# Weight sums moved from GpSimd to VectorE, second-layer operands prepared half a step sooner, and two tail projections spread over the first two fast-product steps

## The diff under test

- GpSimd's `sums` is now issued by VectorE, in the same order and with the same semaphores, as `first_sums(p)` in the plain tiles and `second_sums(u)` in the later steps. GpSimd keeps only the low parts.
- In the plain tiles the sums of set p are made at the step listed in `prep_steps` and split one step later; the list itself changes. SyncE issues the loads and stores of the sets in another order.
- In a second-layer step u, VectorE and ScalarE split the sums of u + 1 in the middle of the step and the raw blocks of u + 2 at its end, where the sums of u + 2 are made too.
- The plain tiles' last two projections, 12 matmuls each, are made in steps v = 0 and v = 1, ahead of product 5; one of them stood before step 0. The copy of their result moves from v = 1 to v = 2, and ScalarE's copy of product 5 comes earlier in v < 3.
- The scratch tiles of the gate are dealt out in another way (`prod0, prod1, prod0, prod1`).

```diff
-        prep_steps = {(0, 10): 0, (0, 12): 1, (0, 14): 2, (1, 0): 3, (1, 2): 4, (1, 4): 5, (1, 6): 6,
+        prep_steps = {(0, 9): 0, (0, 12): 1, (1, 1): 2, (1, 2): 3, (1, 4): 4, (1, 5): 5, (1, 7): 6,
                       (1, 8): 7}
...
+            for p in range(2):
+                load_s(p)
+            for p in range(2):
+                store_slabs(p)
             for p in range(NF1 // 2):
-                load_s(p)
-                store_slabs(p)
-                if p:
-                    store_s(p - 1)
-            store_s(NF1 // 2 - 1)
+                if p + 2 < NF1 // 2:
+                    load_s(p + 2)
+                    store_slabs(p + 2)
+                store_s(p)
...
-            for v in range(1, V1 + NF2):
-                if v <= V1:
-                    low_parts(v - 1, 0)
-                    low_parts(v - 1, 1)
-                if 0 <= v + 1 - V1 < NF2:
-                    second_sums(v + 1 - V1)
-                if v <= V1:
-                    low_parts(v - 1, 2)
-                    low_parts(v - 1, 3)
+            for v in range(1, V1 + 1):
+                for i in range(4):
+                    low_parts(v - 1, i)
...
-            project(NT - 1, NF1 - 2)
...
-                if v == 0:
-                    project(NT - 1, NF1 - 1)
-                else:
+                if v:
                     pe.wait_ge(u2_copied, v)
                     product(7, v - 1, main_b[(v - 1) % 2], False).then_inc(p7_done, 1)
+                if v < 2:
+                    project(NT - 1, NF1 - 2 + v)
...
+            def sums(a11, a12, a21, a22, s1, s2, s3, s4, ready, n):
+                nc.vector.tensor_tensor(s1, a21, a22, ALU.add).then_inc(ready, 1)
+                nc.vector.tensor_tensor(s3, a11, a21, ALU.subtract).then_inc(ready, 1)
+                dve.wait_ge(ready, 4 * n + 1)
+                nc.vector.tensor_tensor(s2, s1, a11, ALU.subtract).then_inc(ready, 1)
+                dve.wait_ge(ready, 4 * n + 3)
+                nc.vector.tensor_tensor(s4, a12, s2, ALU.subtract).then_inc(ready, 1)
+
+            def first_sums(p):
+                dve.wait_ge(s_loaded[p % 2], 16 * (p // 2 + 1))
+                if p >= 2:
+                    dve.wait_ge(s_stored[p % 2], 16 * (p // 2))
...
+            def second_sums(u):
+
+                v = V1 + u
+                dve.wait_ge(ab_loaded, 16 * (u + 1))
+                dve.wait_ge(p4_done, v - WBUF + 1)
+                if u >= WBUF:
+                    dve.wait_ge(op_stored[u % WBUF], 16 * (u // WBUF))
...
                     if (t, f) in prep_steps:
-                        split_s(prep_steps[t, f])
+                        first_sums(prep_steps[t, f])
+                    if (t, f - 1) in prep_steps:
+                        split_s(prep_steps[t, f - 1])
...
-                s = [prod1, prod0, prod0, prod1][i]
+                s = [prod0, prod1, prod0, prod1][i]
...
-                if v == 1:
+                if v == 2:
                     copy_y(NT - 1)
                 if 0 <= u + 1 < NF2:
-                    split_ops(u + 1, 0)
+                    split_ops(u + 1, 1)
...
-                if 0 <= u + 1 < NF2:
-                    split_ops(u + 1, 1)
+                if 0 <= u + 2 < NF2:
+                    split_ops(u + 2, 0)
+                    second_sums(u + 2)
```

More of the change, by code:

```diff
@@ L516, in _ @@
                                         qdec[:, 0:TAIL], ALU.mult).then_inc(q_ready, 1)
[L518 to L543, removed]
             def low_parts(p, i):
@@ L826, in split_w1 @@
                                         ALU.subtract).then_inc(w1_ready, 1)
+            def sums(a11, a12, a21, a22, s1, s2, s3, s4, ready, n):
[9 more added lines that the diff above has]
+                    dve.wait_ge(s_stored[p % 2], 16 * (p // 2))
+                a, o = s_raw[p % 2], s_sum[p % 2]
+                sums(a[:, 0, 0:AW], a[:, 0, AW:], a[:, 1, 0:AW], a[:, 1, AW:],
+                     *[o[:, i * AW:(i + 1) * AW] for i in range(4)], s_sums_ready, p)
+            def second_sums(u):
[4 more added lines that the diff above has]
+                    dve.wait_ge(op_stored[u % WBUF], 16 * (u // WBUF))
+                a11, a12, a22, a21 = [ab_raw[:, i * AW:(i + 1) * AW] for i in range(4)]
+                o = wop_sum[v % WBUF]
+                sums(a11, a12, a21, a22, *[o[:, (3 + i) * AW:(4 + i) * AW] for i in range(4)], sums_ready, u)
             def split_s(p):
@@ L1159, in _ @@
                         round_w1(f + EARLY)
-                    if (t, f) in prep_steps:
-                        round_s(prep_steps[t, f])
+                    if (t, f - 1) in prep_steps:
+                        round_s(prep_steps[t, f - 1])
                     if t == NT - 1 and 9 <= f < 9 + OPS:
@@ L1165, in gate_relu @@
             def gate_relu(p, i):
-                s = [prod1, prod0, prod0, prod1][i]
+                s = [prod0, prod1, prod0, prod1][i]
                 h = [a0[p % 2][:, :], a1[:, :], b1[:, :], main_b[p % 2]][i]
                 act.wait_ge([a0_ready, a1_ready, b1_ready, p4_done][i], p + 1)
-                if p and i < 2:
+                if p and i == 0:
+                    act.wait_ge(g_ready, 4 * p - 1)
+                elif p and i == 1:
                     act.wait_ge(gl1_ready, 4 * p)
                 elif i >= 2:
-                    act.wait_ge(g_ready, 4 * p + 2)
-                    if i == 3:
-                        act.wait_ge(gl1_ready, 4 * p)
+                    act.wait_ge(g_ready, 4 * p + i - 1)
                 nc.scalar.activation(s[:, :], h, ACT.Relu, bias=half[:, 0:1], scale=0.5).then_inc(s_ready, 1)
@@ L1186, in gate_high, with copy_p5 @@
                                      ACT.Copy).then_inc(gh1_ready, 1)
+            def copy_p5(v):
+                if v:
+                    act.wait_ge(b1_ready, v)
+                act.wait_ge(p5_done, v + 1)
+                nc.scalar.activation(p5[:, :], p5_b, ACT.Copy).then_inc(p5_copied, 1)
             def step(v):
@@ L1205, in step @@
                     gate_high(v - 1, 1)
-                if 0 <= u + 1 < NF2:
-                    round_ops(u + 1, 0)
                 if gated_before:
                     gate_relu(v - 1, 2)
+                if v < 3:
+                    copy_p5(v)
+                if gated_before:
                     gate_high(v - 1, 2)
@@ L1219, in step @@
                     nc.scalar.activation(ph[g][:, HALF:], prod1[:, :], ACT.Copy).then_inc(ph1_ready, 1)
-                if v == 1:
+                if 0 <= u + 1 < NF2:
+                    round_ops(u + 1, 1)
+                if v == 2:
                     copy_y(NT - 1)
@@ L1225, in step @@
                     copy_rows(u, 0)
[L1226 to L1230, removed]
+                if 3 <= v < V:
+                    copy_p5(v)
                 if gated_before:
@@ L1236, in step @@
                     nc.scalar.activation(ph[g][:, 0:HALF], prod0[:, :], ACT.Copy).then_inc(ph0_ready, 1)
-                if 0 <= u + 1 < NF2:
-                    round_ops(u + 1, 1)
+                if 0 <= u + 2 < NF2:
+                    round_ops(u + 2, 0)
                 if u > 0:
```

## What the kernel has to compute

```python
scores = scale * q @ k.T                      # 4 x 8 heads, 576 tokens, head size 64
attn   = (scores * Dmat) @ v                  # Dmat = gamma ** (i - j) for i >= j, else 0
x  = attn as (2304, 512)
h  = x @ w_in                                 # 512 x 2048
g  = where(h >= 1, h, where(h <= -1, 0, (h + 1)**2 / 4))
x  = g @ w_out                                # 2048 x 512
a, b = x @ w_a, x @ w_b                       # 512 x 1536 each
out = (a * b) @ w_out2                        # 1536 x 512
```

## Where the time went without the edit

| what | before |
|---|---|
| median of 3 runs | 897.81 us |
| the profiled execution's own time | 899.2 us |
| its span | 897.4 us |
| TensorE busy | 864.2 us (96%), 5520 matmuls |
| VectorE busy | 516.6 us (58%) |
| ScalarE busy | 349.0 us (39%) |
| GpSimd busy | 186.7 us (21%) |
| chain that ended last, by engine | TensorE 80%, VectorE 11%, ScalarE 4% |
| DMA, whole span | 188.35 MB, mean 210 GB/s; the fastest of 40 slices 379 GB/s |
| split of the sums, VectorE `split_ops(u, 1)`, 128x1024, line 843 | 12 times, median 1226 ns, from 437.9 to 583.4 us |
| VectorE pass over 128x384, sources in SBUF, line 997 | 548 ns mean |
| `w_ops<-s_op` store of one first-layer set | 1024.0 KB, 8 times |
| `w_ops<-wop` store of one second-layer set | 1792.0 KB, 12 times |

### One profiled run, no edit

The page is one execution under the profiler, slowest core; times in us unless marked ns, Lnnn a source line. Parts: engine busy times, 40 slices in busy tenths (PEclk is TensorE's granted clock), DMA queues, the critical chain, the costliest instruction groups (busy, mean ns, idle before and its releaser), DMA issues.

```text
span 897.4 us, 14103 instructions
## 1 busy us (share of the span) xinstructions
PE 864.2 (96%) x5520; PEld 825.6 (92%) x5520; DVE 516.6 (58%) x873; ACT 349.0 (39%) x650; POOL 186.7 (21%) x198
## 2 busy tenths in 40 slices
PE   7999999999999999999899888999999999999998
PEld 6989998999899999999899877889999999999996
DVE  4686777674545764446866555674434475434353
ACT  1235664554553443434433444342223242223220
POOL 4652125301422232323452233100000000000000
PEclk9999999999999999999999999999999999999999
DMA  9999179867453644463253744565454755454622
GB/s 354 322 367 360 45 248 379 334 218 294 173 184 125 249 176 168 173 237 139 106 203 161 280 190 159 215 235 211 165 211 164 247 199 211 165 211 164 209 73 70
DMA packets 47665, 188.35 MB, mean 210 GB/s; under 512 B 3568, under 2 KB 16368, under 8 KB 38896
## 3 DMA queue, kind: packets, MB, share of 16 engines
q1 hardware_dynamic: 47456, 187.26, 56.9%
q10 hardware_dynamic: 144, 0.20, 0.1%
HBM read 137.63 MB, written 49.81 MB: 209 GB/s over the span
## 4 chain that ended last, share of the span: by engine, by line
PE 80%; DVE 11%; ACT 4%; issue 2%; DMA 1%; SPq 1%; POOL 0%; ACTq 0%; DVEq 0%; POOLq 0%
PE score_b L684 7%; PE score_b L688 7%; PE score_b L686 7%; PE score_a L684 5%; PE score_a L688 5%; PE score_a L686 5%; PE kv_b L724 3%; PE kv_b L725 3%; PE kv_b L723 3%; PE ret_b L724 3%; PE ret_b L725 3%; PE ret_b L723 3%; PE ret_b L707 2%; PE ret_b L705 2%; PE kv_b L707 2%; PE kv_b L705 2%
## 5 line engine op out<-in xcount | busy, mean ns | idle before, releaser
L684 PE MATMUL score_b<-xop_hi,wop 128*128 128x384 f32 x416 | 140.3, 337 | 10.5 <-DVE wop L843 7.3
L688 PE MATMUL score_b<-xop_hi,wop 128*128 128x384 f32 x416 | 139.5, 335 | 0.0
L686 PE MATMUL score_b<-xop_lo,wop 128*128 128x384 f32 x416 | 139.3, 335 | 0.0
L684 PE MATMUL score_a<-xop_hi,wop 128*128 128x384 f32 x312 | 104.7, 336 | 9.1 <-DVE wop L843 6.0
L686 PE MATMUL score_a<-xop_lo,wop 128*128 128x384 f32 x312 | 104.2, 334 | 0.0
L688 PE MATMUL score_a<-xop_hi,wop 128*128 128x384 f32 x312 | 104.2, 334 | 0.0
L684 PEld LDWEIGHTS score_b<-xop_hi,wop 128*128 128x128 f32 x416 | 78.1, 188 | 14.8 <-issue 8.8
L686 PEld LDWEIGHTS score_b<-xop_lo,wop 128*128 128x128 f32 x416 | 78.1, 188 | 1.2
L688 PEld LDWEIGHTS score_b<-xop_hi,wop 128*128 128x128 f32 x416 | 78.1, 188 | 0.0
L1230 ACT ACTIVATE p<-score_b 128x384 f32<-128x384 f32 x52 | 25.5, 490 | 115.7 <-PE score_b L688 115.7
L684 PEld LDWEIGHTS score_a<-xop_hi,wop 128*128 128x128 f32 x312 | 58.6, 188 | 10.8 <-issue 10.2
(11 more groups left out here) (166 smaller groups left out, 2120.2 us busy)
## 6 DMA issues: line engine op xcount, KB each, us to landing
wop<-w_ops SPq DMA_DIRECT2D x40, 1792.0 KB, 7.3
w_ops<-wop SPq DMA_DIRECT2D x12, 1792.0 KB, 6.0
kq<-k_q SPq DMA_DIRECT2D x16, 576.0 KB, 6.8
wo_raw<-w_out SPq DMA_DIRECT2D x9, 1024.0 KB, 9.8
kvt<-kv_tok SPq DMA_DIRECT2D x16, 512.0 KB, 5.8
w_ops<-s_op SPq DMA_DIRECT2D x8, 1024.0 KB, 5.9
wo_hi<-w_outs SPq DMA_DIRECT2D x8, 1024.0 KB, 6.9
wo_lo<-w_outs SPq DMA_DIRECT2D x8, 1024.0 KB, 9.1
```

Source lines behind the costliest of these rows:

```text
L684: pe.matmul(o, w[:, 0, at], xop_hi[b][:, k, :], start=(start and k == 0), stop=False, skip_group_check=True)
L686: pe.matmul(o, w[:, 0, at], xop_lo[b][:, k, :], start=False, stop=False, skip_group_check=True)
L688: mm = pe.matmul(o, w[:, 1, at], xop_hi[b][:, k, :], start=False, stop=(k == 1), skip_group_check=True)
```

## A guess before measuring

TensorE was taken to set the end almost everywhere, VectorE where the change acts. Terms -16 (split waits), +1.5 (turn), +4 (plain tile), -1.5 (projections) gave -12 us, so 885.5 us; 879 to 892 us, 8 times in 10.

## Measured

Change in run time: -0.2%.

| | before | changed |
|---|---|---|
| median of 15 runs | 897.94 us | 896.11 us |
| lowest to highest | 897.59 to 898.59 us | 895.06 to 897.46 us |
| span of the profiled execution | 897.4 us | 894.9 us |
| TensorE busy | 864.2 us | 867.1 us |
| VectorE busy | 516.6 us | 525.5 us |

The ratio is 0.998, with a 95% interval of 0.9972 to 0.9988: faster by 1.8 us, where 12 were predicted, and outside the range of 879 to 892 us.

A forecast was written before the change was run, and what follows sets the result against it.

The forecast's parts named there:

- Nearly all of the 13.3 us of waits go, 16 us off: Nine second-layer steps: TensorE's waits for the split of the weights' sums nearly all go, 16 us off.
- 1.5 us back at the turn: Turn to the second layer: two more sets of sums on busy VectorE cost 1 to 2 us, summed as +1.5.
- VectorE is idle long enough for the extra passes, and the turn costs 1 to 2 us: Second-layer steps: VectorE's idle time holds about 1.5 us of added passes per set; the turn costs 1 to 2 us.
- The plain tile loses 3 to 6 us, since 13.6 MB do not pass in 29 us: Second plain tile: 13.6 MB need 36 to 40 us against 29 us of steps, so TensorE may lose 3 to 6.
- The moved projections give 1.5 us back: Steps 0 and 1: spreading the last projections over both gives about 1.5 us back.
- my +4 us: Second plain tile: the loss of 3 to 6 us, entered in the sum as +4 us.
- 14.5 forecast: Second layer: 16 us off for the split waits and 1.5 us given back at the turn.

The follow-up runs named there:

- another pair of kernels: Changed kernel with step 3's load first and a third list of steps: second-layer sums on VectorE 882.78 us, on GpSimd one step sooner than before 879.61 us.
- one of the variants: Changed kernel with all sums on GpSimd, old load and store order, step 3's load first, and first-layer splits listed from (0,8): 881.18 us.

## Looking back

### Why the prediction was wrong

**The outcome.** The change makes the kernel faster by 1.8 us (897.94 to 896.11 us) because a real gain of about 10 us in the second layer is nearly eaten by two new stops of TensorE that the rest of the change makes: one in the second plain tile, where VectorE waits for stores, and one at step 3, where a load of operands is late. Undoing them one at a time gave 7.1 us (old list of steps, 889.05 us) and 5.6 us (that load ahead of the output weights, 890.47 us), both together 12.45 us (883.66 us).

**"Nearly all of the 13.3 us of waits go, 16 us off": right in kind, too large.** The waits went altogether. With the second layer's part alone the kernel took 887.92 us, 10.1 us less, where I had summed 16 us off and 1.5 us back at the turn. In four long steps (518 to 572 us) the gain was 1.9 us each, just what I had priced. I multiplied it by nine, though the waits of the others had not been looked at one by one. In two short steps of under 9 us, and at the last of the nine waits, TensorE stood for other results of VectorE instead (for up to 1.3 and 1.1 us), so that the nine together gave about 9 us.

**"VectorE is idle long enough for the extra passes, and the turn costs 1 to 2 us": wrong for the short steps, and the turn was a gain.** The same half step with the sums left on GpSimd took 885.27 us, 2.65 us less than with them on VectorE; in another pair of kernels the difference was 3.2 us. At the turn the 2.7 us in which TensorE was idle went, 1.6 us of waiting for VectorE came, and TensorE was 0.9 us better off (1.4 us with GpSimd's sums). That GpSimd's work slows VectorE's passes was seen (951 to 1224 ns for a pass over 768 columns with both sources in SBUF), but it costs less than the passes themselves.

**"The plain tile loses 3 to 6 us, since 13.6 MB do not pass in 29 us": the mechanism was right, the size too small.** VectorE waited 11.5 us for stores, at 387 GB/s. Putting the stores ahead in the queue with the same bytes gave only 1.65 us, spreading the sets gave 7.1 us and took the waits away, so it is bytes per time far more than the place in the queue. Two terms were missing. TensorE waited 6.8 us but lost 10.4 us in this tile, as the stop of 4.95 us was followed by some microseconds in which the granted clock was 0.66 in the mean, that is for a good part at 1.2 in place of 2.4 GHz; this added 2.7 us. And the new list leaves the steps around the change of tile empty, which won back 4.6 us that the kernel before lost there. The first layer's part alone gave 903.50 us, 5.5 us slower, so the two missing terms, of about 3 and 5 us, partly cancelled, and it is luck that my +4 us came near.

**"The moved projections give 1.5 us back": the step that failed.** With no load late they, and the small edits that go with them, give 2.4 us. But moving the last projection into step 1 also moved the 4 MB of output weights that wait for it, and the operands of step 3 stand behind them in the queue. TensorE waited 4.6 us and again ran at a low clock. Issuing that load first gave 5.6 us, and I had no term for it. I followed the moved matmuls and not the loads released by them.

By runs that isolate the parts: -10.1 (second layer), +5.5 (first layer), -2.4 (projections), +5.6 (late load) make -1.4 us; measured are -1.8 us. Of the 10.6 us between forecast and result, about 5.6 are the late load, 4.4 the second layer (14.5 forecast, 10.1 measured), 1.5 the plain tile, and 0.9 came back with the projections. (The sum of -12 us from 897.81 us is 885.8 us, not 885.5; nothing else hangs on it.)

**Still open.** Whether GpSimd or VectorE should make the first layer's sums was not separated: no pair of runs differs in that alone. An estimate from runs with the old list: with all sums on VectorE 883.66 us, less the 2.65 to 3.2 us of the second layer's sums, is 880.5 to 881.0 us, against 882.89 us with all on GpSimd, which speaks for VectorE there. The 1.8 us stop for low parts of gated values in one of the variants was not traced further. The profile of the changed kernel is 1.5 us ahead already at the end of the attention part, where nothing was changed and every variant was 0.7 to 1.7 us ahead of this one profile of before; I take it for a property of that one execution, which took 899.2 us against a median of 897.94 us; no run shows it.

### What to carry to other kernels

Ask of every moved instruction which transfers wait for its semaphore and what stands behind them in the queue: 12 matmuls moved by one step cost 5.6 us through a load that nobody had touched. When an engine that others wait for takes over work that has waits for transfers of its own, those waits are now in its order; count the bytes that must pass between two of them. And price a stop of TensorE at more than its length, and a wait repeated over steps step by step, since in short steps another wait stands right behind it.

### What the runs showed of the hardware

- After the stop of 4.95 us (TensorE goes on at 187.16 us) the granted clock was 0.66 in the mean from 185 to 195 us; after one of 4.56 us it was 0.66 from 235 to 245 us; after one of 1.72 us (168.98 us) it stayed at 1.00. Between them it went either way. After 2.77 us at the change of tile of the kernel before it was 0.70 from 135 to 140 us, after 2.73 us at its turn to the second layer 1.00 from 439 to 449 us. The Trainium skill, TensorE: Matmul & The Clock Gate, Part 1, says that a gate grants 2.4 GHz to a busy array and 1.2 GHz to an idle one; the rows agree in kind, as every one of these means lies between half and full speed. After each of the two longer stops TensorE lost another 2.7 us to the clock, without a wait.
- A pass of VectorE with both sources in SBUF took longer while GpSimd made the sums, 1224 for 951 ns over 768 columns in the mean; one with a source in PSUM did not (550 ns both times).
- The queues moved 387 GB/s over 35 us in the changed kernel, more than the 379 GB/s of the best slice of before.
